# Turned probabilities laid out by block of keys, subtile and token, in an attention and two gated layers on one Trainium2 core

**Profile.** One profiled execution on the slowest core, in us unless ns is written; L12 is line 12 of the kernel. 1 busy time (PEld: TensorE's weight loads), 2 busy tenths in 40 slices (PEclk: granted clock), 3 DMA queues, 4 the chain that ended last, 5 costly groups with the idle time before them and its releaser, 6 DMA issues.

```text
span 1324.3 us, 17884 instructions
## 1 busy us (share of the span) xinstructions
PE 1291.7 (98%) x5844; PEld 1074.0 (81%) x5844; DVE 1229.4 (93%) x1161; ACT 1141.4 (86%) x1312; POOL 443.2 (33%) x208
## 2 busy tenths in 40 slices
PE   6898999999999999999999999999999999999997
PEld 6786888888888888888888888888888888888875
DVE  4797999999999999999999999999999999998888
ACT  1865989989989899889898898998998989988986
POOL 0845225135143152250440522513514315222021
PEclk9998999999999999999999999999999999999999
DMA  9112220311302203203112022031130220220000
GB/s 334 18 21 44 57 56 9 64 44 22 64 18 46 55 8 63 50 14 63 31 33 59 10 58 55 8 63 44 19 63 19 45 56 1 56 56 1 9 9 16
DMA packets 152148, 58.23 MB, mean 44 GB/s; under 512 B 103088, under 2 KB 149296, under 8 KB 151856
## 3 DMA queue, kind: packets, MB, share of 16 engines
q1 hardware_dynamic: 152112, 57.77, 19.1%
HBM read 16.84 MB, written 6.29 MB: 17 GB/s over the span
## 4 chain that ended last, share of the span: by engine, by line
PE 90%; DVE 5%; POOL 1%; ACT 1%; SPq 1%; DMA 1%; issue 1%; ACTq 0%
PE ps L864 37%; PE ps L890 37%; PE ps L752 7%; PE ps L739 7%; DVE g_lo L670 2%; DVE gate L664 2%; SPq L278 1%; PE ps L791 1%; PE ps L783 1%; POOL probs L341 1%; DMA kv_sb<-in_kv 0%; PE ps L798 0%; POOL gate L411 0%; DVE negmax L560 0%; ACT gate L498 0%
## 5 line engine op out<-in xcount | busy, mean ns | idle before, releaser
L670 DVE TENSOR_TENSOR g_lo<-gate,g_hi 128x1024 fp32r<-128x1024 f32 x384 | 558.5, 1454 | 4.7 <-ACT g_hi L512 4.6
L664 DVE SCALAR_TENSOR_TENSOR gate<-gate,ps 128x1024 f32<-128x1024 f32 x384 | 464.6, 1210 | 13.9 <-ACT gate L506 8.8
L512 ACT ACTIVATE g_hi<-gate 128x1024 fp32r<-128x1024 f32 x384 | 402.7, 1049 | 8.3 <-DVE gate L664 8.3
L346 POOL TENSOR_TENSOR pt_lo<-pt,pt_hi 128x1024 fp32r<-128x1024 f32 x66 | 158.8, 2406 | 630.8 <-ACT pt_hi L435 630.8
L890 PE MATMUL ps<-g_hi,w_hi 128*128 128x512 f32 x768 | 301.6, 393 | 4.2 <-DVE g_lo L670 3.2
L890 PE MATMUL ps<-g_hi,w_lo 128*128 128x512 f32 x768 | 299.5, 390 | 0.0
L890 PE MATMUL ps<-g_lo,w_hi 128*128 128x512 f32 x768 | 299.4, 390 | 0.0
L341 POOL TENSOR_TENSOR probs<-probs,rinv 128x768 f32<-128x768 f32 x96 | 223.1, 2334 | 73.9 <-DVE rinv L569 73.9
L496 ACT ACTIVATE gate<-ps 128x1024 f32<-128x1024 f32 x192 | 196.1, 1021 | 56.8 <-PE ps L864 52.8
L498 ACT ACTIVATE gate<-ps 128x1024 f32<-128x1024 f32 x192 | 197.2, 1027 | 53.8 <-PE ps L864 53.7
L506 ACT ACTIVATE gate<-gate 128x1024 f32<-128x1024 f32 x185 | 196.4, 1061 | 5.9
(11 more groups left out here) (75 smaller groups left out, 1421.2 us busy)
## 6 DMA issues: line engine op xcount, KB each, us to landing
pt<-turned_p SPq DMA_DIRECT2D x352, 96.0 KB, 2.2
kv_sb<-in_kv SPq DMA_DIRECT2D x12, 512.0 KB, 8.6
out<-out_sb SPq DMA_DIRECT2D x96, 64.0 KB, 1.8
q_in<-in_q SPq DMA_DIRECT2D x88, 64.0 KB, 2.2
w_raw<-in_moe_w_in SPq DMA_DIRECT2D x2, 1024.0 KB, 15.7
out_sb<-in_q SPq DMA_DIRECT2D x1, 256.0 KB, 10.1
q_in<-in_q SPq DMA_DIRECT2D x1, 256.0 KB, 12.7
w_sr_sb<-in_w_sr SPq DMA_DIRECT2D x1, 64.0 KB, 6.9
```

The lines of the kernel that those rows point to most:

```text
L346: nc.gpsimd.tensor_tensor(piece(pt_lo, g), piece(pt, g), piece(pt_hi, g).bitcast(F32), ALU.subtract).then_inc(pt_lo_done, 1)
L512: nc.scalar.activation(g_hi[:, n % RING, :], gate[:, n % RING, :], ACT.Copy).then_inc(g_hi_done, 1)
L664: nc.vector.scalar_tensor_tensor(out=gate[:, n % RING, :], in0=gate[:, n % RING, :], scalar=6.0 if mlp == 1 else 1.0, in1=hidden, op0=ALU. ...
L670: nc.vector.tensor_tensor(g_lo[:, n % RING, :], gate[:, n % RING, :], g_hi[:, n % RING, :].bitcast(F32), ALU.subtract).then_inc(g_lo_done, 1)
```

**Old kernel.**

| | us |
|---|---|
| median of 3 runs | 1326.18 (1325.37 to 1329.43) |
| profiled execution | 1326.04 |
| its span | 1324.3 |
| PE busy | 1291.7 |
| DVE busy | 1229.4 |
| ACT busy | 1141.4 |
| POOL busy | 443.2 |
| mean granted clock of PE | 0.996 |

**Computes.**

```python
def _attn_ref(q, kv, w_sr):
    kv_pool = kv.reshape(B, H // r, r, W // r, r, C).mean(axis=(2, 4))      # r = 4
    k = v = kv_pool.reshape(B, -1, C) @ w_sr                                # 768 keys
    s = (1.0 / np.sqrt(C)) * (q @ k.transpose(0, 2, 1))
    a = np.exp(s - s.max(-1, keepdims=True))
    a /= a.sum(-1, keepdims=True) + 1e-09
    return a @ v
def _moe_ref(x, w_in, w_out):       # first layer
    h = x @ w_in
    return (h * np.clip(h + 3.0, 0.0, 6.0) / 6.0) @ w_out
def _moe2_ref(x, w_in, w_out):      # second layer, beta = 1
    h = x @ w_in
    return np.where(h >= 1, h, np.where(h <= -1, 0.0, (h + 1) ** 2 / 4)) @ w_out
```

**Change tried.** Only layouts change; every instruction stays in its place in the order.
- `turned_p` is laid by block of 32 keys m (24), subtile r and token: block m of subtile r begins at word 128m + 32r. The transpose L575 therefore writes 24 runs of 32 words, 128 words apart, where it wrote one run of 768.
- A move (L278) takes one run of 768 words of each of its 32 rows, and lays it as one run; before it took four runs of 192 words, one of each subtile.
- `pt`, `pt_hi` and `pt_lo` then have the order token block, key block, subtile, token in the block, where it was subtile, token block, key block, token.
- `piece`, which L435 and L346 read and write by, is 4 runs of 256 words where it was 16 of 64.
- `key_block`, which a value matmul streams, is 4 runs of 128 words where it was 16 of 32. So that x keeps its order of tokens, the matmul (now L753) writes its bank in that order too: 16 runs of 32 words in place of one of 512.

```diff
-        turned_p = sb("turned_p", [P, SUB, KEYS], F32)
+        turned_p = sb("turned_p", [P, SUB * KEYS], F32)
...
         def key_block(tile, b):
-            return tile[:].rearrange("p (g b i) -> p b g i", b=KB, i=BLK)[:, b]
+            return tile[:].rearrange("p (g b r i) -> p b g r i", b=KB, r=SUB, i=BLK)[:, b]
...
         def piece(tile, g):
-            return tile[:].rearrange("p (g f) -> p g f", g=GROUPS)[:, :, 2 * BLK * g:2 * BLK * (g + 1)]
+            return tile[:].rearrange("p (g f) -> p g f", g=QUADS)[:, :, 2 * P * g:2 * P * (g + 1)]
...
                         sp.dma_start(
-                            pt[d * BLK:(d + 1) * BLK, :].rearrange("p (r t f) -> p r t f", r=SUB, t=QUADS)[:, :, b],
-                            turned_p[b * BLK:(b + 1) * BLK, :, d * QK:(d + 1) * QK]).then_inc(p_moved, 16)
+                            pt[d * BLK:(d + 1) * BLK, b * KEYS:(b + 1) * KEYS],
+                            turned_p[b * BLK:(b + 1) * BLK, d * KEYS:(d + 1) * KEYS]).then_inc(p_moved, 16)
...
-                nc.vector.transpose(turned_p[:, r, :], probs[:, r, :]).then_inc(p_turned, 1)
+                nc.vector.transpose(turned_p[:].rearrange("p (m r j) -> p r m j", r=SUB, j=BLK)[:, r],
+                                    probs[:, r, :].rearrange("p (m j) -> p m j", j=BLK)).then_inc(p_turned, 1)
...
-                        last = nc.tensor.matmul(ps[:, x_bank(a), :].rearrange("p (g i) -> p g i", i=BLK), left[:, cols],
+                        last = nc.tensor.matmul(ps[:, x_bank(a), :].rearrange("p (r g i) -> p g r i", r=SUB, i=BLK), left[:, cols],
                                                 key_block(right, b),
```

**After the run.** The changed kernel takes 1321.1 us in the median of 8 executions (1319.65 to 1322.79), the kernel before 1325.93 beside it (8 executions, 1325.37 to 1329.43). Executions of most kernels here fall in two groups some 3 us apart (before: 1325.4 to 1326.2 and 1328.4 to 1329.4; changed: 1319.7 to 1320.3 and 1321.9 to 1322.8), so a median can lie in either. Lower group against lower group the change is 5.8 us by their medians, upper against upper 6.6.

A forecast was written before the change was run, and what follows sets the result against it. PE was taken to bound the kernel, busy 1291.7 of 1324.3 us. Start 2.5 + 2.5 - 0.3 = 4.7 plus 0.4 in the value matmuls gives 5.1 less: 1320.9, by the median 1321.1, stated 1321.0; range 1314 to 1328.

The forecast's parts named there:

- Step 1: Sixteen moves (L278) at the start: issue interval falls from 0.65 to 0.46 us, gaining 2.5 us, between 0 and 3.3.
- Steps 2 and 3: Start, first value matmuls: PE's wait falls from 5.0 to 2.5 us, and the clock staying up behind it gains another 2.5.
- step 3: Behind PE's wait at the start: after only 2.5 us of waiting the clock stays up, gaining 2.5 us, ends 0 and 2.5.
- POOL as the next to be late: Third piece's pt_lo at the start: POOL can come only 1.3 us earlier, which gives back 0.3 us.
- Step 4, reading: 396 value matmuls reading four runs of 128, not sixteen of 32: gain 0.4 us, ends -6.0 and 0.
- The first rival: Short runs made value blocks long: 4.0 to 6.0 us more gained there, time 1316.5 or 1314.5; chance 0.24.
- the score pair: Score matmuls: 0.178 us each with twelve runs of 32 (first two tiles), 0.177 with one of 384 (later); sized the reading gain.
- Step 4, writing: Value matmuls writing PSUM in sixteen runs of 32: taken as 0, with +4.0 or, at half pace, +100 us as bounds.
- Steps 5 and 6: ACT's pt_hi, POOL's pt_lo and DVE's transpose (1044, 2406, 972 ns): the new run shapes change nothing.
- the second rival: Moves at the start are issued no faster or just a little; wait and clock fall stay, time 1325 to 1326; chance 0.22.
- The third rival: Pieces in PSUM cost the 396 value matmuls PE time, or slow the transpose: 1325 at 10 ns each, 1341 at 50; chance 0.14.
- what would show it: Signs: issue interval 0.46 against 0.65, idle time 2.5 against 5.0, clock 1.00 against 0.50, value blocks 1.42 against 1.36 to 1.39.

The follow-up runs named there:

- m_split_moves: The changed kernel with every move cut in two, 32 moves of 48 KB a tile in place of 16 of 96 KB: 1361.12 us.
- c_pool_moves: The changed kernel with six of the sixteen moves of tile 2 issued by POOL's queue and ten by SP: 1316.35 us.
- g_read16: The changed kernel with value matmuls again reading sixteen runs of 32 and writing one run of 512, all else kept: 1325.78 us.
- d_scores_runs: The changed kernel with keys in natural order: scores of tiles 2 to 23 read twelve runs of 32, tiles 0 and 1 one of 384: 1319.35 us.
- a_write_pieces: The kernel before, old layouts, with value matmuls writing PSUM in 16 runs of 32 and still reading sixteen short runs: ratio to before 1.0006.
- h_hidden32: The changed kernel with the 2304 hidden-block matmuls also reading and writing in 16 runs of 32 words: 1339.27 us.

**Why the prediction was right in its number and wrong in its reasons.**

Forecast 1321.0, measured 1321.1, and faster by over 0.3% (0.4%) as forecast. The sum was right by luck: two of its terms failed in opposite directions by nearly the same amount. 4.7 us were expected at the start, and about none of it came; 0.4 us were expected in the value matmuls, and 5.7 came. Even the agreement to 0.1 us depends on how many executions fell in either group: the change by the rows is 5.7, the forecast had 5.1.

- **Step 1, the moves, failed.** It took 0.46 us for an issue with one run a row, from the loads of kv. Measured: 0.635 from one to the next, 592 ns each. The step had seen that the issue sets the pace and not the data, and that the count of runs alone does not set the issue, and had put 0.65 as its upper end; then it chose by likeness of form. The loads of kv are issues from DRAM to SBUF over 128 rows, the moves from SBUF to SBUF over 32; which of these differences makes the price was not tested. The nearer row was L278 itself, the same instruction between the same memories. m_split_moves adds that the bytes don't set it: 591 ns with half of them. The Trainium skill, "DMA: Bandwidth & Descriptors", section "Why small descriptors are slow (HBM only)", has it that transfers within SBUF do not suffer from small pieces. It speaks of the transfer and not of the issue. The trace agrees for runs of 768 and of 3072 bytes: the last move of tile 2 took 2.15 us from its issue to its landing with the first and 2.13 with the second. The issue, 603 and 592 ns, is nearly the same too.
- **Steps 2 and 3, PE's wait and the clock, did not happen,** as they hung on step 1: 4.95 us of idle time, clock 0.50 behind it. The two experiments with a second queue bear out their mechanism: with a wait of 1.5 us the clock stayed at 1.00, and the value block behind it took 1.66 in place of 2.93, 1.3 us less. That the clock stays up with 2.5 us, as step 3 took it, remains untested. POOL as the next to be late (0.3 us) did not show even there: in c_pool_moves PE waited for pt_lo only once, for 1.5 us.
- **Step 4, reading, was mis-sized:** 0.4 us taken, 4.7 measured by g_read16 and 5.7 by the rows. The first rival had it: blocks of 1.36, and the block behind shorter too (by 0.024 and not 0.03, as it was 1.384). What misled was the score pair, which held two differences that cancelled, and is of matmuls that in the loop pay nothing for short runs (d_scores_runs). The plainer row had been in view all along: 1.42 beside 1.36, for matmuls of the same shape in the same loop, with the runs as the only difference.
- **Step 4, writing, was right:** nothing. The Trainium skill, "PSUM — Partial Sum Buffer", section "Specifications (TRN2)", says that any non-contiguous access slows matmuls significantly. Here the trace disagrees: 16 runs of 32 words are written at 1.42 us a block as one run is (a_write_pieces), and at 1.36 in the changed kernel. For the reading side, which is SBUF, a cost exists, but it is small (7 to 10 ns in 227) and absent with eight runs of 64.
- **Steps 5 and 6 were right:** 1044, 2410 and 970 ns.
- **Rivals.** What happened is the second rival at the start and the first in the middle, together. The prediction had each alone, the second at 1325 to 1326 and the first at 1316.5. The combination, 1326.0 - 5 = 1321, falls on the forecast's own number, so the time could not have told them apart; the signs named under "what would show it" did, at once: issue interval 0.635, idle time 4.95, clock 0.50, value blocks 1.36. The third rival did not occur.

**What to carry to other kernels.**

Where the same pair of matmuls can be found with the same shape in the same loop, its difference is the price of what differs; a pair from two places of the program may hold a second difference that hides the first. The burst of sixteen moves from one queue was timed by the number of its issues: longer runs in them brought nothing, twice as many cost 10 us at that place, and six of them on another queue won 3.5 us there. With eight on the other queue it was no longer the issues that set the end. And a forecast of several terms is tested by its terms: a total that agrees to 0.1 us hid here that four of six steps had failed in whole or in part.

**What was not expected of the hardware.**

- A matmul of 512 columns whose streamed operand is read from SBUF in sixteen runs of 32 words (128 bytes) takes 7 to 10 ns longer (blocks of six 1.40 to 1.42 against 1.36), and the block of six behind it is 0.02 to 0.03 us longer as well. Eight runs of 64 and four of 128 cost nothing, and writing in runs of 32 nothing. Score matmuls of 384 columns with twelve runs of 32 take 5 ns longer in the first tiles and no longer in the loop. Two kernels had blocks of 1.42 (before, a_write_pieces) and two of 1.40 (g_read16, h_hidden32). What makes this difference, and why the cost appears between eight runs of 64 and sixteen of 32, the runs did not show.
- The issue of a move of 32 rows within SBUF took 0.59 us on SP for 48 KB and for 96 KB, 0.60 with four runs a row. On POOL's queue the median was 0.50 us an issue (six), on ACT's 0.62 (four, one of them 1.30).
- The opening of 45 us, the same work in all twelve profiled kernels but for the way that keys are laid in two of them, ends about 2 to 3.5 us later in six of them. From 31 to 35 us the granted clock is 0.99 or 1.00 in the six early ones and 0.50 to 0.72 in the six late ones, and part of the delay (1.75 us in the pair shown above) has come before that, where the same transposes still take nearly twice as long.
